# Moving the split of the first expert's down weights from the attention's tail into the routing, with an earlier wait for the gate rows

## What was changed

- In the attention, GpSimd splits only w1[0], high and low part of each piece in turn, and all of it after the last pair's remainder ("c") products; the set-up of the constants for the routing comes behind that.
- SyncE issues the loads of w2[0] after the store of the last but one pair.
- In the routing, ScalarE makes the high parts of w2[0] ahead of its exponentials, and GpSimd the low parts, followed by the low parts of w1[1], both ahead of the gathers. The low parts of w2[1] come behind the first gathers of the last tiles.
- ScalarE waits for the low parts of w2[0] between w1[1] and w2[1].
- TensorE waits for the gate rows once, at the end of the first pair's body, and no longer in each "x" step.

```diff
--- before.py
+++ after.py
@@ -404,18 +404,13 @@
 
                 for h in range(2):
                     sp.wait_ge(kq_copied[h], 16 * COPIES * PAIRS)
-
-                def load_down(j):
+                store(LAST - 1, 0, "last")
+                for j in range(RAW):
 
                     sp.wait_ge(shared.w_ready[0], j + 1)
                     sp.dma_start(shared.early_raw[j][:, :].rearrange("p (c d) -> p c d", d=512),
                                  w2[0].rearrange("(g c p) d -> g p c d", p=P, g=RAW)[j]
                                  ).then_inc(shared.early_loaded[j], 16)
-
-                for j in range(RAW - 1):
-                    load_down(j)
-                store(LAST - 1, 0, "last")
-                load_down(RAW - 1)
                 store(LAST, 1, "tail")
                 sp.wait_ge(x_stored[0], 16 * X_STORES)
 
@@ -519,6 +514,21 @@
                 late = ((B - 1) * SUMS, (B - 1) * 2 * E)
                 body(LAST - 2, 1, "mid", late)
                 body(LAST - 1, 0, "mid", late, sums=False)
+
+                pool.wait_ge(pv_done, upto(LAST, "last", is_prob, ("c", 2)))
+                for j in range(RAW):
+
+                    pool.wait_ge(shared.early_loaded[j], 16)
+                    hi, lo = (w_sb[0][:, part * WCOLS + j * PIECE:part * WCOLS + (j + 1) * PIECE] for part in range(2))
+                    z = zeros[:, :].rearrange("p (o d) -> p o d", o=1).broadcast_to([P, PIECE // P, P])
+                    nc.gpsimd.tensor_tensor(
+                        hi.rearrange("p (o d) -> p o d", d=P), shared.early_raw[j][:, :].rearrange("p (o d) -> p o d", d=P),
+                        z, ALU.add).then_inc(shared.w_hi_done, 1)
+                    pool.wait_ge(shared.w_hi_done, j + 1)
+                    nc.gpsimd.tensor_tensor(lo, shared.early_raw[j][:, :], hi.bitcast(F32), ALU.subtract
+                                            ).then_inc(shared.w_ready[0], 1)
+                    if j == 1:
+                        sum_gates(LAST, LAST % 2, "last", late)
 
                 nc.gpsimd.memset(shared.ones[:, :], 1.0)
                 nc.gpsimd.memset(shared.ones_e[:, :], 1.0)
@@ -545,41 +555,7 @@
                 pool.wait_ge(gates_chain, 3)
                 nc.gpsimd.tensor_scalar(n[upper, 16:18], n[upper, 16:18], 9.0, None, ALU.add).then_inc(gates_chain, 1)
                 pool.wait_ge(gates_chain, 4)
-                nc.gpsimd.tensor_scalar(w[upper, :], w[upper, :], float(D), None, ALU.subtract).then_inc(gates_chain, 1)
-                pool.wait_ge(gates_chain, 5)
-
-                def first_of(n, j):
-
-                    at = j * PIECE
-                    z = zeros[:, :].rearrange("p (o d) -> p o d", o=1).broadcast_to([P, PIECE // P, P])
-                    nc.gpsimd.tensor_tensor(
-                        w_sb[n][:, at:at + PIECE].rearrange("p (o d) -> p o d", d=P),
-                        shared.early_raw[j][:, :].rearrange("p (o d) -> p o d", d=P), z, ALU.add
-                    ).then_inc(shared.w_hi_done, 1)
-
-                def second_of(n, j):
-
-                    at = j * PIECE
-                    pool.wait_ge(shared.w_hi_done, RAW * n + j + 1)
-                    nc.gpsimd.tensor_tensor(w_sb[n][:, WCOLS + at:WCOLS + at + PIECE], shared.early_raw[j][:, :],
-                                            w_sb[n][:, at:at + PIECE].bitcast(F32), ALU.subtract
-                                            ).then_inc(shared.w_ready[n], 1)
-
-                pool.wait_ge(s_ready, MAXIMA * LAST)
-                for j in range(RAW):
-                    pool.wait_ge(shared.early_loaded[j], 16)
-                    first_of(0, j)
-
-                pool.wait_ge(pv_done, upto(LAST, "last", is_prob, ("c", 2)))
-                for j in range(RAW):
-                    second_of(0, j)
-                sum_gates(LAST, LAST % 2, "last", late)
-
-                pool.wait_ge(s_ready, MAXIMA * PAIRS)
-                for j in range(RAW):
-                    pool.wait_ge(shared.early_loaded[j], 32)
-                    first_of(1, j)
-                    second_of(1, j)
+                nc.gpsimd.tensor_scalar(w[upper, :], w[upper, :], float(D), None, ALU.subtract)
 
             @block.scalar
             def _(act):
@@ -807,10 +783,6 @@
                                               for n in range(3)])
                     elif what == "x":
 
-                        if i == 0:
-
-                            pe.wait_ge(gate_rows_ready, 4)
-                            pe.wait_ge(gates_loaded, 16 * 8)
                         pe.wait_ge(o_free, 3 * p - 1 + i)
                         for n in range(*X_TILES[i]):
                             at = (n - X_TILES[i][0]) * ROW
@@ -922,6 +894,10 @@
                             if is_prob(lagged(kind, n)):
                                 products(p, par, kind, n - LAG, lagged(kind, n))
                         fill(p, par, kind, j, LAST_X, g_at)
+                    if kind == "first":
+
+                        pe.wait_ge(gate_rows_ready, 4)
+                        pe.wait_ge(gates_loaded, 16 * 8)
 
                 pe.wait_ge(consts_ready, 2)
                 pe.wait_ge(kq_loaded, 16 * KQ_DMAS)
@@ -1058,6 +1034,10 @@
             o = (parity * 2 + part) * WCOLS + at
             return w_sb[n][:, o:o + cols]
 
+        def source(e, j):
+
+            return shared.early_raw[j % RAW][:, :] if isinstance(e, int) and e == 0 else raw[j % RAW][:, :]
+
         with nc.Block() as block:
 
             @block.sync
@@ -1100,21 +1080,23 @@
                         n, at = (0, j * PIECE) if j < W1P else (1, (j - W1P) * PIECE)
 
                         pool.wait_ge(w_hi_done, PIECES * e + j + 1)
-                        nc.gpsimd.tensor_tensor(w_part(n, parity, 1, at, PIECE), raw[j % RAW][:, :],
+                        nc.gpsimd.tensor_tensor(w_part(n, parity, 1, at, PIECE), source(e, j),
                                                 w_part(n, parity, 0, at, PIECE).bitcast(F32), ALU.subtract
                                                 ).then_inc(w_ready[n], 1)
+
+                residues(0, 0, range(W1P, PIECES))
+                residues(1, 1, range(W1P))
 
                 for i in range(2):
                     pool.wait_ge(shared.x_stored[i], 16 * X_STORES)
                 pool.wait_ge(tokens_ready, 1)
                 for i in range(FIRST):
                     gather(gx[i], i, gathered_x[i])
-                residues(1, 1, range(W1P))
                 for i in range(KEPT):
                     gather(shared.kept[:, i * D:(i + 1) * D], FIRST + i, kept_gathered)
-                residues(1, 1, range(W1P, PIECES))
                 for i in range(LATE):
                     gather(xs_late[:, i * D:(i + 1) * D], TILES - LATE + i, last_gathered)
+                residues(1, 1, range(W1P, PIECES))
                 pool.wait_ge(last_saved, 16)
                 for i in range(LATE):
                     gather(xs_late[:, i * D:(i + 1) * D], FIRST + KEPT + i, late_gathered)
@@ -1157,6 +1139,7 @@
                                                            min_val=1, max_val=FH * TILES + 1))
                         down_limit = act.snap(act.value_load(down_i[0:1, bass.ds(e - 2, 1)],
                                                              min_val=1, max_val=TILES + 1))
+                    early = isinstance(e, int) and e == 0
                     for j in pieces:
                         n, at = (0, j * PIECE) if j < W1P else (1, (j - W1P) * PIECE)
                         if ring_wait and j == 0:
@@ -1166,12 +1149,15 @@
 
                             act.wait_ge(down_done, down_limit)
 
-                        act.wait_ge(raw_loaded[j % RAW], 16 * ((PIECES // RAW) * (e - 1) + j // RAW + 1))
-                        nc.scalar.activation(w_part(n, parity, 0, at, PIECE), raw[j % RAW][:, :], ACT.Copy
+                        if early:
+                            act.wait_ge(shared.early_loaded[j % RAW], 32)
+                        else:
+                            act.wait_ge(raw_loaded[j % RAW], 16 * ((PIECES // RAW) * (e - 1) + j // RAW + 1))
+                        nc.scalar.activation(w_part(n, parity, 0, at, PIECE), source(e, j), ACT.Copy
                                              ).then_inc(w_hi_done, 1)
 
                         ahead = j + RAW - 1
-                        if isinstance(e, int) and e == 1 and j == 0:
+                        if early or (isinstance(e, int) and e == 1 and j == 0):
                             continue
                         if last and ahead >= PIECES:
                             continue
@@ -1188,13 +1174,17 @@
 
                 for j in range(RAW):
                     load(1, j)
+                first_parts(0, 0, ring_wait=False, pieces=range(W1P, PIECES))
 
                 act.wait_ge(exp_in, 1)
                 nc.scalar.activation(big[1][:, :], big[0][:, :], ACT.Exp)
                 nc.scalar.activation(big[3][:, :].rearrange("p (t e) -> p t e", e=E),
```

(5 more changed lines are left out.)

## What the kernel has to compute

```python
# attention: q, k, v are (4, 8, 1152, 64); pairs of queries are averaged
attn = softmax(scale * mean_of_pairs(q) @ k.T); x = (attn @ v) as (2304, 512) rows
# experts: w1 (8, 512, 1024), w2 (8, 1024, 512)
logits = x @ w_gate; e_idx = argmax(logits, axis=1)
gate_w = softmax(logits)[e_idx]; eom = sigmoid(x @ w_output_gate)
for e in range(8):
    mask = e_idx == e
    h = np.maximum(x[mask] @ w1[e], 0.0)
    out[mask] = gate_w[mask, None] * eom[mask, e, None] * (h @ w2[e])
# gated feed-forward: w_gate, w_val (512, 1536), w_out (1536, 512)
g = x @ w_gate; out = (g * sigmoid(g) * (x @ w_val)) @ w_out
```

## Baseline

| what | value |
|---|---|
| median of 3 runs | 1455.11 us (1450.78 to 1457.91) |
| profiled execution | 1457.91 us, its span 1456.2 us, mean granted clock 0.969 |
| TensorE busy | 1366.3 us (94%) |
| VectorE, ScalarE, GpSimd busy | 59%, 43%, 26% |
| 560 to 590 us (last pair) | TensorE busy 28.56 of 30 us, clock 1.00 |
| 604 to 616 us (end of the attention) | TensorE busy 8.60 of 12 us, clock 0.50 |
| 616 to 637 us (routing) | TensorE busy 5.57 of 21 us, clock 0.50; VectorE busy 13.12 us |
| 660 to 690 us (first experts) | TensorE busy 26.58 of 30 us, clock 0.92 |
| TensorE's waits for GpSimd's residues, 610 to 800 us | 12.9 us in two waits |

### One profiled run, no edit

The page is one execution under the profiler, slowest core; times in us unless marked ns, Lnnn a source line. Parts: engine busy times, 40 slices in busy tenths (PEclk is TensorE's granted clock), DMA queues, the critical chain, the costliest instruction groups (busy, mean ns, idle before and its releaser), DMA issues. The chain is left out here.

```text
span 1456.2 us, 24529 instructions
## 1 busy us (share of the span) xinstructions
PE 1366.3 (94%) x7653; PEld 1203.2 (83%) x7653; DVE 854.9 (59%) x1622; ACT 621.4 (43%) x1523; POOL 384.0 (26%) x307
## 2 busy tenths in 40 slices
PE   3999999999999999759978999998999999999998
PEld 2788888888888888647866888877999999999997
DVE  2879999999999998573433444436532323232232
ACT  2778888888888887311244001005411111111111
POOL 2222222222222224656789014023101010200000
PEclk9899999999999999769999999999999999999999
DMA  7665555555555564256557212015400000000000
GB/s 166 142 149 132 126 125 125 125 125 125 125 125 133 130 133 128 72 179 221 190 190 231 71 61 92 22 44 166 124 30 15 30 15 31 15 15 8 0 23 22
DMA packets 125023, 144.91 MB, mean 100 GB/s; under 512 B 48352, under 2 KB 90848, under 8 KB 122912
## 3 DMA queue, kind: packets, MB, share of 16 engines
q1 hardware_dynamic: 109872, 103.37, 28.9%
q10 hardware_dynamic: 11648, 29.36, 6.3%
q0 software_dynamic: 3440, 11.27, 2.7%
HBM read 84.48 MB, written 19.66 MB: 72 GB/s over the span
## 5 line engine op out<-in xcount | busy, mean ns | idle before, releaser
L609 ACT ACTIVATE p_hl<-ps_t 128x512 fp32r<-128x512 f32 (+1 forms) x336 | 196.0, 586 | 83.3 <-PE ps_t L783 80.4
L733 DVE TENSOR_TENSOR p_hl<-ps_t,p_hl 128x512 fp32r<-128x512 f32 (+1 forms) x336 | 217.4, 667 | 17.4 <-ACT p_hl L609 10.4
L861 PE MATMUL ps_o<-p_hl,v_hl 128*128 128x512 f32 x576 | 204.9, 437 | 1.2 <-DVE kept_rows L683 1.2
L783 PE MATMUL ps_t<-ident,probs 128*128 128x128 f32 x1296 | 196.6, 274 | 2.0 <-DVE p_hl L733 1.7
L783 PEld LDWEIGHTS ps_t<-ident,probs 128*128 128x128 f32 x1296 | 160.2, 140 | 28.4 <-DVE p_hl L733 4.2
L625 ACT ACTIVATE probs<-ps_s_late,neg_max 128x384 f32<-128x384 f32 x288 | 165.2, 578 | 29.8 <-DVE neg_max L676 28.2
L1671 ACT ACTIVATE silu<-ps_g 128x384 f32<-128x384 f32 x72 | 35.4, 492 | 313.8 <-PE ps_g L1777 313.8
L895 PE MATMUL ps_s_late<-kq_t 128*128 128x384 f32 x640 | 159.8, 360 | 8.4 <-ACT probs L625 7.3
L1724 DVE TENSOR_TENSOR silu<-ps_g,silu 128x384 f32<-128x384 f32 x72 | 40.1, 557 | 210.1 <-ACT silu L1671 210.1
L1103 POOL TENSOR_TENSOR w_parts<-raw_w,w_parts 128x1024 fp32r<-128x1024 f32 x56 | 132.2, 2402 | 93.4 <-ACT w_parts L1170 93.4
L1170 ACT ACTIVATE w_parts<-raw_w 128x1024 fp32r<-128x1024 f32 x56 | 58.5, 1058 | 214.9 <-POOL w_parts L1103 99.3
(11 more groups left out here) (196 smaller groups left out, 2860.8 us busy)
## 6 DMA issues: line engine op xcount, KB each, us to landing
raw_w<-in_moe_w ACTq DMA_DIRECT2D x56, 512.0 KB, 4.0
kq_t<-kept_rows SPq DMA_DIRECT2D x32, 608.0 KB, 6.3
kq_t<-kept_rows SPq DMA_DIRECT2D x32, 320.0 KB, 7.1
raw_k<-in_k SPq DMA_DIRECT2D x32, 288.0 KB, 5.6
raw_v<-in_v SPq DMA_DIRECT2D x16, 576.0 KB, 5.0
kq_t<-kept_rows SPq DMA_DIRECT2D x32, 288.0 KB, 6.6
raw_q<-in_q SPq DMA_DIRECT2D x32, 256.0 KB, 4.0
y_by_slot<-x_out SPq DMA_DIRECT2D x25, 256.0 KB
```

Source lines behind the costliest of these rows:

```text
L609: nc.scalar.activation(p_hi[prob_ring(kind, m)][:, 0:w], T[ring(kind, j)][:, 0:w], ACT.Copy).then_inc(hi_ready, 1)
L733: nc.vector.tensor_tensor(p_lo[n][:, 0:w], t[:, 0:w], p_hi[n][:, 0:w].bitcast(F32), ALU.subtract).then_inc(t_free, 1)
L783: last = nc.tensor.transpose(dst[:, n * P:(n + 1) * P], src, ident[:, :])
L861: last = nc.tensor.matmul(O[:, :], v_hl[v_par][:, c * P:(c + 1) * P], part[:, :], start=(i == 0 and n == 0), stop=(i == CH - 1 and n == 1))
```

## Expected

The prediction took TensorE, 94% busy, to bound nearly the whole span. It summed 12 us for the gate rows and 16 us for the routing, less 5 us given back, to +23 us: 1478 us, range 1465 to 1491 us.

## On the chip

Change in run time: +1.0%.

| | median | lowest to highest |
|---|---|---|
| before | 1453.78 us | 1450.78 to 1457.91 us (4 runs) |
| changed | 1470.47 us | 1467.75 to 1474.95 us (4 runs) |

The ratio is 1.0101 (95% interval 1.0077 to 1.0126), which is 14.7 us; the two medians are 16.7 us apart. Single executions of either kernel scatter by 7 us in these runs, and those of the changed kernel by 11.5 us over all that are on record (1463.41 to 1474.95 us). The two traces at hand came from opposite ends of that: their spans are 1456.2 us (before) and 1462.1 us (changed), only 5.9 us apart.

A forecast was written before the change was run, and what follows sets the result against it.

The forecast's parts named there:

- the two stalls: TensorE waiting for the gate rows after the first pair's body, 12 us, and the routing's late first gather, 16 us.
- 12 us of it reach the end: First pair's end: TensorE stands from 58.5 to about 70.8 us for the gate rows, 12.3 us, all on the path.
- the 2 us that were allowed: After the gate-row wait: 2 us added for TensorE's restart at a lower clock.
- 2 us of idle time: After the gate-row wait: 2 us taken off for idle time that the next stretch already has.
- The first gather comes 16 us later: Routing: eight GpSimd residues ahead of the first gather also hold VectorE's operations between SBUF tensors; 16 us taken.
- GpSimd's queue alone: Routing: eight residues end near 638 us, where the gather began at 630.93 us, so at least 7 us late.
- The estimate of 19 us for a full stop: Routing: VectorE's chain stands until 638 us, its remaining 11.7 us put the gather at 650 us, 19 us late.
- 5 us come back among the first tiles: 660 to 690 us: last tiles' gathers and rows' first store come earlier after the first gather; 5 us back.
- The store that was named: First tiles: the rows' first store, claimed to come earlier after the first gather, part of the 5 us given back.
- The rival of the forecast: Both waits hide; earlier weights remove TensorE's 12.9 us of residue waits and those 5 us: 1437 us; faster 0.03.

## Review

### Why the two stalls were forecast right and the sum came out too large

The forecast was 1478 us (1465 to 1491) from 1455.11 us: +23 us. Measured were 1470.47 us beside 1453.78 us, a ratio of 1.0101, or +14.7 us. The direction was right, each stall was forecast with its mechanism, and the sum was too large since one gain was missing from it, one was a little too small, and both stalls were set too high. Each kernel was traced twice; "the second pair" below are the second traces, with spans of 1453.3 and 1466.8 us, and "the first pair" those of 1456.2 and 1462.1 us. The residues are the low parts of the weights, which GpSimd computes.

**The main cause of the outcome** is that GpSimd's eight residues (those of w2[0] and w1[1]), put ahead of the first gather, hold VectorE's routing chain. Eight operations of that chain took 16.15 us where they take 1.57 us undisturbed (most 2.27 instead of 0.17 us), and the stretch from the first load of raw_w to the first gather grew by just that, from 14.7 to 29.3 us. TensorE's two waits for that chain grew by 14.6 us in all. With four residues ahead the stretch was 21.2 us, with none (low parts of w2[0] not computed, those of w1[1] behind the first two gathers) 14.7 us. The kernel with none took 1457.97 us, 10.7 us under the changed kernel's 1468.70 us; by the ratios to the kernel before, 1.0028 and 1.0094, it is 9.6 us. This is two thirds of the outcome. That run leaves work out and does not only move it, so how much of the 9.6 us a kernel with all the residues could get back was not measured.

The held operations go from SBUF to SBUF, with one input (the casts, the operations with a constant) or two; two that read PSUM took 0.17 and 0.31 us between held ones. The Trainium skill, "SBUF — State Buffer", section "Who interferes with whom", says that VectorE contends with a GpSimd instruction that reads SBUF where it has two SBUF inputs, and with GpSimd where it works in a mode that uses both ports, which copies, casts and tensor_scalar can enter, and that the second to issue blocks fully until the first is done. The traces agree, with one VectorE operation per residue of 2.3 us. In one place they show more: a product of two SBUF tensors that began at 637.43 us before the change took 5.52 us and outlasted the ends of two of GpSimd's residues (9.34 us for four from 633.43 us), up to the end of the last. So the wait is not bounded by one GpSimd instruction.

Step by step:

1. *TensorE stands 12.3 us for the gate rows, and 12 us of it reach the end.* The stall was right: 12.1 and 12.5 us in two traces, as TensorE reached the new wait at 59 us and the last of the eight small loads, behind the loads of pair 2 in SyncE's queue, landed at 71 us. It restarts at the lower clock level: three rounds of transposes and products took 4.8 us (71.00 to 75.78 us) instead of 2.7, the 2 us that were allowed. The size at the end was too large. With the wait back in the x steps the kernel took 1461.17 instead of 1468.70 us, 7.5 us by the medians and 5.7 us by the ratios, and TensorE began the last remainder products of the attention 7 to 8 us earlier than in the traces with the early wait. Against the kernel before they came 10.1 us late in the second pair of traces and 8.0 us in the first. What was taken off was too little: the forecast took off 2 us of idle time. The kernel before has two waits of 1.30 and 0.98 us in the next stretch and a slow spell behind them (granted clock 0.64 from 77 to 80 us and 0.77 from 80 to 90 us). The changed kernel has neither of the two waits and a clock of 1.00 from 77 us on. The 12 us were 6 to 8 us by the timed runs.
2. *The first gather comes 16 us later, as VectorE is held.* It was 14.6 us. The step's reason held; that GpSimd's queue alone would make it 7 us late had no part in it: in the changed kernel GpSimd was done with the residues and waited another 7.67 us for the tokens. The estimate of 19 us for a full stop was too high since one operation gets through behind each residue.
3. *5 us come back among the first tiles.* It was 6.2 us in the second pair (later by 20.7 us at the first gather, by 14.5 us at the third tile's rows) and 10.3 us in the first, so the 5 us were near only in one of the two. In the second pair none of it came by the first tile's rows (32.8 us behind the first gather before, 33.0 us after) and 4.3 us by the second's. The store that was named fits that: in the first pair the copy of the second tile's rows waited 9.20 us for the store of the first before, and 4.11 us for TensorE after. The other 4 us of the first pair fall ahead of the first tile's rows (32.7 us behind the first gather before, 28.7 us after), where in that trace of the changed kernel TensorE's wait was short and its clock did not fall a second time. The residues of w1[1] no longer fall on VectorE's work for the coefficients, where one product took 5.52 us before and 0.31 us after; that this gained anything at the end is not shown.
4. *The tail of the attention was left out of the sum.* This is the step that was missing. With w2[0] moved out of the tail, GpSimd ends its splitting before VectorE's first small operation for the normalisers, which takes 0.17 instead of 1.73 us, and TensorE waits 1.39 instead of 2.88 us for the outputs. These 1.5 us are in all six traces that have w2[0] out of the tail. In both traces of the changed kernel TensorE's last matmuls also run at 2.4 GHz (granted clock 1.00) where they ran at 1.2 GHz (0.50) in the first trace before: 18 small matmuls took 2.21 instead of 4.08 us. With the clock the tail gave back 4.3 us in the second pair of traces and 5.7 us in the first. But the clock's part is not a steady gain of the change: in three of the six traces it fell although VectorE's operation took 0.17 us, the 18 matmuls took 3.35 to 3.44 us, and the tail was 2.5 us longer than in the other three. What decides whether it falls is open.

The sum with the measured sizes of the second pair is 10.4 - 4.3 + 14.6 - 6.2 - 1.0 = +13.5 us (the last term is what came back behind the third tile). The timed runs of that comparison give 13.7 us by the ratio (1.0094) and 16.2 us by the medians. The 10.4 us of the gate wait are read at GpSimd's last sum in the attention, which adds 0.3 us to TensorE's delay of 10.1 us; the timed runs give the wait 6 to 8 us, and this difference lies within the scatter of the kernel, in which single executions differ by 7 us. So that one pair of traces comes out at 13.5 us is in part luck; the first pair is 5.9 us apart.

The rival of the forecast, that both stalls hide and the earlier residues remove TensorE's 12.9 us of waits for them, did not come: these waits were 12.4 us in the first trace of the changed kernel. They are set by TensorE itself: ScalarE goes on with the next expert's high parts only when TensorE has left the buffers, and GpSimd waits for ScalarE. From 700 to 800 us ScalarE waited 27.4 us for TensorE in the changed kernel, and GpSimd 20.4 us for ScalarE.

Another order of GpSimd's work gained nothing: with all eight residues behind the gathers of the first 11 tiles the chain ran free (14.7 us), but the kernel took 1468.11 us, since the second tile already needs expert 1, and TensorE stood 15.65 us for its residues.

### What to carry to other kernels

Before work is put into an idle stretch of GpSimd, look at what VectorE does there: as long as GpSimd is busy there, a serial chain of small SBUF operations pays up to one whole GpSimd instruction (2.3 us here) for each of them, however short it is. Take from each engine's row what a stage lasts without company, and look for a place for the filler where VectorE reads PSUM or waits; no run here tried such a place. A wait that is lifted out of a loop must stand behind the time at which its load lands, not only ahead of the first use: here it stood 12 us too early, and TensorE of the kernel before never stood for the gate rows in its profile. And when a change moves work out of a stretch, price that stretch too: the tail gave back 4 to 6 us in the pairs of traces that the forecast did not hold, of which 1.5 us are there in every trace.

### What the runs showed of the hardware that was not expected

- The order in which VectorE gets its turn is not fixed: in the routing it came in behind each of GpSimd's residues (2.27 us per operation), while one product waited through two of their ends and took 5.52 us (5.43 and 5.36 us in two other traces, 0.84 us in a third).
- Not every operation is held. Beside four residues (637.98 to 647.41 us, in the run with none ahead of the gather), two operations with a constant took 1.90 and 2.08 us instead of 0.18 and 0.24 us, while a reduction and a reciprocal beside the same residues took their usual 0.30 and 0.27 us.
- GpSimd loses nothing that can be seen in this contest: the eight residues of the changed kernel took 9.36 and 9.24 us for four with eight VectorE operations held beside them, and the next four, at 670.65 us, 9.48 us.
- The time from the first gather to the first tile's rows differs between two executions of one program, 28.7 and 33.0 us, by a wait of TensorE of 2.0 instead of 0.35 us and a second fall of its clock behind it.
